# Strided attention by row classes modulo 8, with the mask added by TensorE

### What does this kernel compute?

```python
B, H, S, D = q.shape                      # 4, 8, 576, 64
scores = scale * np.matmul(q, k.transpose(0, 1, 3, 2))
rel = pos[:, None] - pos[None, :]
mask_local = (rel >= 0) & (rel < 32)
mask_strided = (rel >= 0) & (pos[None, :] % 32 == pos[:, None] % 32)
# heads 0..3 use mask_local, heads 4..7 mask_strided
scores = np.where(masks, scores, -1e9)
scores = scores - np.max(scores, axis=-1, keepdims=True)
attn = np.exp(scores)
attn = attn / (np.sum(attn, axis=-1, keepdims=True) + 1e-09)
attn_out = np.matmul(attn, v)
x = _moe_ref(attn_out as 2304 rows of 512, w_gate, w_output_gate, w1, w2)
return _moe2_ref(x, w_gate, w_val, w_out, rms_g)
```

### Which lines change?

A strided unit is now one of 8 row classes modulo 8 of a batch: 72 rows against 72 keys, its own q, k and v, with one load for each. A batch has 14 units instead of 12. The 72 by 72 mask keeps the keys with equal residue modulo 32. The masks are bf16, and TensorE adds them: two matmuls of a bf16 identity with the mask, each over two heads, start the accumulation that the scores then go into. VectorE takes the maximum straight from PSUM and ScalarE the exponentials from PSUM too, without sums; v has a column of ones (65 columns a head), so that the sums come out of the product with v. Scores run two units ahead instead of one, the q and k transposes four ahead instead of seven; load buffers are 7 deep. Loads of router weights and the first expert chunks move from the start into the last batch. Twelve matmuls on constants are issued before the first transposes.

```diff
-GROUPS = [6, 6, 5, 5, 5, 5]
-GROUP0 = [sum(GROUPS[:g]) for g in range(TILES)]
-UNITS = 2 * TILES
+CLASSES = 8
+CT = S // CLASSES
+UNITS = TILES + CLASSES
 NU = B * UNITS
-QKB = 6
+QKB = 7
+VB = 7
+LEAD = 4
+QK_AHEAD = QKB + LEAD - 1
+QSB = 4
+WARM = 12
+DV = DH + 1
 SCALE = DH ** -0.5
-NEG = -1e9
+NEG = -1e9 / SCALE
...
         def unit(j):
 
-            t = j % TILES
             if j >= TILES:
-                rows = GROUPS[t] * STEPS
-                return False, t, rows, rows, mask_stride
-            return True, t, QT, P, mask_first if t == 0 else mask_local
+                return False, j - TILES, CT, CT, mask_stride
+            return True, j, QT, P, mask_first if j == 0 else mask_local
+
+
+        def class_rows(ap, i):
+
+            return ap.rearrange("o h (i c) d -> c i (o h) d", c=CLASSES)[i]
...
             def load_qk(b, j, w, wait=True):
-                local, t, *_ = unit(j)
-                h0 = 0 if local else HL
-                rows = [pinned(src[b, h0:h0 + HL, t * QT:(t + 1) * QT, :].rearrange("o h p d -> p (o h) d"))
-                        for src in (q, k)]
+                local, t, nq, _, _ = unit(j)
+                if local:
+                    rows = [src[b, 0:HL, t * QT:(t + 1) * QT, :].rearrange("o h p d -> p (o h) d") for src in (q, k)]
+                else:
+                    rows = [class_rows(src[b, HL:H, :, :], t) for src in (q, k)]
+                rows = [pinned(src) for src in rows]
                 if wait:
 
                     sp.wait_ge(qkT_ready, w - (QKB - 1))
                 for n in range(2):
-                    dst = qk_in[:, j % QKB, n, :].rearrange("p (h d) -> p h d", h=HL)
+                    dst = qk_in[0:nq, j % QKB, n, :].rearrange("p (h d) -> p h d", h=HL)
                     sp.dma_start(dst, rows[n]).then_inc(qk_loaded[j % QKB], 16)
 
             def load_v(b, j, n, wait=True):
                 local, t, _, nk, _ = unit(j)
                 if local:
-                    rows = [v[b, 0:HL, key0(t):key0(t) + P, :].rearrange("o h p d -> p (o h) d")]
+                    rows = v[b, 0:HL, key0(t):key0(t) + P, :].rearrange("o h p d -> p (o h) d")
                 else:
-                    rows = [v[b, HL + h, :, :].rearrange("o (i r) d -> r (o i) d", r=STRIDE)
-                            [GROUP0[t]:GROUP0[t] + GROUPS[t]] for h in range(HL)]
-                rows = [pinned(src) for src in rows]
+                    rows = class_rows(v[b, HL:H, :, :], t)
+                rows = pinned(rows)
                 if wait:
 
-                    sp.wait_ge(attn_ready, n - 3)
-                if local:
-                    dst = v_in[:, j % 4, :].rearrange("p (h d) -> p h d", h=HL)
-                    sp.dma_start(dst, rows[0]).then_inc(v_loaded[j % 4], 16)
-                else:
-                    for h in range(HL):
-                        sp.dma_start(v_in[0:nk, j % 4, h * DH:(h + 1) * DH], rows[h])\
-                          .then_inc(v_loaded[j % 4], 16)
+                    sp.wait_ge(attn_ready, n - VB + 1)
+                sp.dma_start(v_in[0:nk, j % VB, :, 0:DH], rows).then_inc(v_loaded[j % VB], 16)
...
+            for j in range(1, UNITS - VB + 1):
+                loads(lambda o: ONE(B - 1), (B - 1) * UNITS + j, j, qk=j + QK_AHEAD < UNITS)
+                if 2 <= j < 6:
+                    early_half(*divmod(j - 2, 2))
+                if j == 6:
+                    for n, src in enumerate((w_gate, w_eom)):
+                        sp.dma_start(gates[:, :, n * E:(n + 1) * E], src.rearrange("(c p) e -> p c e", p=P))\
+                          .then_inc(gates_in, 16)
+                    sp.dma_start(g_row[:, :], rms_g.rearrange("(o d) -> o d", o=1).to_broadcast([P, D]))\
+                      .then_inc(gates_in, 16)
+            rows_stored(2)
+            for t in range(2 * MTT):
+                load_x(t)
...
             def copy_qkT(j, w, first=False):
 
-                local, t, *_ = unit(j)
+                local, t, nq, _, _ = unit(j)
                 act.wait_ge(qkT_ready, w + 1)
                 if not first:
 
-                    act.wait_ge(scores_ready, w - 6)
-                src = ps[:, j % 2, 0:4 * QT]
-                if local:
-                    dst = qk_local[:, :, t * QT:(t + 1) * QT]
-                    src = src.rearrange("p (c s) -> p c s", c=4)
-                else:
-                    n = QT // STRIDE
-                    dst = qk_stride[:, :, :, t * n:(t + 1) * n]
-                    src = src.rearrange("p (c i r) -> p c r i", c=4, i=n)
+                    act.wait_ge(scores_ready, w - QSB + 1)
+                src = ps[:, j % 2, 0:4 * nq].rearrange("p (c s) -> p c s", c=4)
+                dst = qk_local[:, :, t * QT:(t + 1) * QT] if local else qk_class[:, t % QSB, :, :]
                 act.activation(dst, src, ACT.Copy).then_inc(qkT_copied, 1)
...
             def exps(j, n, first=False):
                 _, _, nq, nk, _ = unit(j)
-                r = j % 2
                 act.wait_ge(max_ready, n + 1)
                 if not first:
 
                     act.wait_ge(probsT_ready, n - 1)
-                    act.wait_ge(rinv_ready, n - 1)
                 for ch in range(HL):
-                    head = ch % 2 * 2 + ch // 2
-                    last = act.activation(probs[0:nq, r, ch, 0:nk], masked[0:nq, r, ch, 0:nk], ACT.Exp,
-                                          bias=neg_max[0:nq, r, ch:ch + 1],
-                                          accum_out=sums[0:nq, r, head:head + 1])
+                    at = ch % 2 * 2 * P
+                    last = act.activation(probs[0:nq, j % 2, ch, 0:nk],
+                                          ps[0:nq, 2 + 2 * (j % 2) + ch // 2, at:at + nk], ACT.Exp,
+                                          bias=neg_max[0:nq, j % 2, ch:ch + 1], scale=SCALE)
                 last.then_inc(probs_ready, 1)
...
-            def mask_max(j, n, first=False):
-                _, _, nq, nk, mask = unit(j)
+            def row_max(j, n):
+                _, _, nq, nk, _ = unit(j)
                 r = j % 2
                 dve.wait_ge(scores_ready, n + 1)
-                if not first:
+                if not (isinstance(n, int) and n < 2):
 
                     dve.wait_ge(probs_ready, n - 1)
                 src = ps[0:nq, 2 + 2 * r:4 + 2 * r, :].rearrange("p b (c n) -> p (b c) n", c=2)[:, :, 0:nk]
-                dve.scalar_tensor_tensor(masked[0:nq, r, :, 0:nk], src, SCALE,
-                                         mask[0:nq, 0:nk].unsqueeze(1).to_broadcast([nq, HL, nk]),
-                                         ALU.mult, ALU.add).then_inc(scores_masked, 1)
-                dve.wait_ge(scores_masked, n + 1)
-                dve.tensor_reduce(neg_max[0:nq, r, :], masked[0:nq, r, :, 0:nk], AX.X, ALU.max,
-                                  negate=True).then_inc(max_ready, 1)
+                dve.tensor_reduce(raw_max[0:nq, r, :], src, AX.X, ALU.max, negate=True).then_inc(raw_max_ready, 1)
+                dve.wait_ge(raw_max_ready, n + 1)
+                dve.tensor_scalar(neg_max[0:nq, r, :], raw_max[0:nq, r, :], SCALE, None, ALU.mult)\
+                   .then_inc(max_ready, 1)
...
             def normalise(j, n):
                 _, _, nq, _, _ = unit(j)
                 r = j % 2
                 dve.wait_ge(attn_ready, n + 1)
+                heads = ps[0:nq, 7, 0:HL * DV].rearrange("p (h d) -> p h d", h=HL)
+                dve.tensor_scalar(sums[0:nq, r, :].unsqueeze(2), heads[:, :, DH:DV], 1e-9, None,
+                                  ALU.add).then_inc(sum_ready, 1)
+                dve.wait_ge(sum_ready, n + 1)
+                dve.reciprocal(rinv[0:nq, r, :], sums[0:nq, r, :]).then_inc(rinv_ready, 1)
                 dve.wait_ge(rinv_ready, n + 1)
                 if not (isinstance(n, int) and n < 2):
 
                     dve.wait_ge(x_stored[r], stores_before(j, n))
-                dve.tensor_tensor(x_out[0:nq, r, :].rearrange("p (h d) -> p h d", h=HL),
-                                  ps[0:nq, 7, 0:HL * DH].rearrange("p (h d) -> p h d", h=HL),
+                dve.tensor_tensor(x_out[0:nq, r, :].rearrange("p (h d) -> p h d", h=HL), heads[:, :, 0:DH],
                                   rinv[0:nq, r, :].unsqueeze(2).to_broadcast([nq, HL, DH]),
                                   ALU.mult).then_inc(attn_copied, 1)
...
             def transpose_qk(b, j, w, first=False):
+                _, _, nq, _, _ = unit(j)
                 pe.wait_ge(qk_loaded[j % QKB], b * (32 * UNITS // QKB) + (j // QKB + 1) * 32)
                 if not first:
 
                     pe.wait_ge(qkT_copied, w - 1)
                 for n in range(2):
                     for pair in range(2):
-                        col = (n * 2 + pair) * QT
-                        last = nc.tensor.transpose(ps[:, j % 2, col:col + QT],
-                                                   qk_in[:, j % QKB, n, pair * P:(pair + 1) * P],
-                                                   ident[0:QT, 0:QT])
```

(165 more changed lines are left out.)

23 lines of the change are left out of this document (7 added, 16 removed).

### What did one profiled run look like?

How to read it: one execution, slowest core, us unless ns; L and a number is a source line. 1 busy time by engine, 2 the same in 40 slices (tenths; PEclk the granted TensorE clock), 3 DMA queues, 4 the chain that set the end, 5 groups by cost and what they waited for, 6 DMA issues and landing times.

```text
span 1050.2 us, 16518 instructions
## 1 busy us (share of the span) xinstructions
PE 983.0 (94%) x5258; PEld 865.7 (82%) x5259; DVE 468.0 (45%) x761; ACT 347.2 (33%) x918; POOL 220.9 (21%) x230
## 2 busy tenths in 40 slices
PE   7999998745999999999994899999999999999998
PEld 6888887624888888888883799999999999999997
DVE  3666668569163364662701553333333333332323
ACT  4555554322444444444442321211211211211111
POOL 1111111105455555554632100000000000000000
PEclk9999999986999999999998799999999999999999
DMA  8454443607353453561711300000000000000000
GB/s 204 109 133 100 110 111 113 205 22 256 135 170 120 160 200 120 200 206 43 224 46 45 116 5 23 35 11 21 30 10 20 30 10 20 30 0 0 31 1 30
DMA packets 95265, 90.70 MB, mean 86 GB/s; under 512 B 66240, under 2 KB 66240, under 8 KB 95232
## 3 DMA queue, kind: packets, MB, share of 16 engines
q1 hardware_dynamic: 84736, 67.68, 21.2%
q0 software_dynamic: 6896, 16.02, 4.9%
q10 hardware_dynamic: 3600, 6.57, 1.6%
HBM read 74.23 MB, written 16.00 MB: 86 GB/s over the span
## 4 chain that ended last, share of the span: by engine, by line
PE 88%; DVE 5%; ACT 2%; DMA 2%; issue 1%; SPq 1%; POOL 0%; ACTq 0%; DVEq 0%; POOLq 0%
PE ps L1476 29%; PE ps L1494 14%; PE ps L1399 13%; PE ps L1383 13%; PE ps L1258 4%; PE ps L1236 4%; PE ps L1246 3%; PE ps L1214 2%; PE ps L1411 2%; PE ps L1362 1%; ACT probs L652 1%; PE ps L1308 1%; PE ps L1453 1%; SPq L364 1%; DVE arena L972 1%
## 5 line engine op out<-in xcount | busy, mean ns | idle before, releaser
L1476 PE MATMUL ps<-n_t,arena 128*128 (+1 forms) x1728 | 315.0, 337 | 1.4 <-DVE n_t L1140 1.4
L1476 PEld LDWEIGHTS ps<-n_t,arena 128*128 128x128 f32 x1728 | 305.3, 189 | 8.2 <-DVE n_t L1140 1.8
L1494 PE MATMUL ps<-arena,u_split 128*128 128x512 f32 x648 | 164.0, 397 | 0.9 <-DVE u_split L1153 0.9
L1383 PE MATMUL ps<-arena,x_t 128*128 x600 | 146.2, 400 | 6.0 <-POOL x_t L544 3.5
L1399 PE MATMUL ps<-arena,h_t 128*128 x600 | 146.7, 399 | 3.5 <-POOL h_t L553 3.5
L969 DVE CAST arena<-stage 128x2048 fp32r<-128x2048 f32 x39 | 65.8, 1687 | 176.2 <-PE ps L1399 171.6
L1494 PEld LDWEIGHTS ps<-arena,u_split 128*128 128x128 f32 x648 | 119.7, 188 | 24.2 <-ACT u_split L821 1.3
L1383 PEld LDWEIGHTS ps<-arena,x_t 128*128 128x128 f32 x600 | 113.3, 192 | 29.4 <-issue 6.6
L1399 PEld LDWEIGHTS ps<-arena,h_t 128*128 128x128 f32 x600 | 111.7, 190 | 29.4 <-issue 6.8
L1146 DVE TENSOR_TENSOR act_u<-act_u,ps 128x384 f32<-128x384 f32 x72 | 39.8, 552 | 184.9 <-ACT act_u L810 184.9
L553 POOL TENSOR_TENSOR h_t<-h_raw_t,h_t 128x512 fp32r<-128x512 f32 x50 | 89.4, 1791 | 129.8 <-ACT h_raw_t L746 129.4
(11 more groups left out here) (151 smaller groups left out, 928.5 us busy)
## 6 DMA issues: line engine op xcount, KB each, us to landing
stage<-in_moe_w_dram SPq DMA_DIRECT2D x32, 1024.0 KB, 5.1
y_slots<-y_out ACTq DMA_DIRECT2D x25, 256.5 KB, 2.7
qk_in<-in_q_dram SPq DMA_DIRECT2D x48, 96.0 KB, 2.4
qk_in<-in_k_dram SPq DMA_DIRECT2D x48, 96.0 KB, 2.7
x_g<-x_rows SPq DMA_DIRECT2D x18, 256.0 KB, 3.4
out_dram<-o_buf SPq DMA_DIRECT2D x18, 256.0 KB, 2.0
v_in<-in_v_dram SPq DMA_DIRECT2D x24, 128.0 KB
stage<-in_moe_w_gate_dram SPq DMA_DIRECT2D x3, 1024.0 KB, 5.1
```

What stands on the lines that cost most here:

```text
L1383: last = mm_(ps[:, f, :], x_t[:, pa, cc, :], arena[:, bass.ds(off + col, 512)], start=cc == 0 and n == 0, stop=cc == KD - 1 and n == 2)
L1476: last = mm_(ps[:, 2 * n + j % 2, 0:MT], arena[:, col:col + P], rows, start=cc == 0 and i == 0, stop=cc == KD - 1 and i == 2)
L1494: last = mm_(ps[:, 4 + t, :], u_split[:, j % 2, pa, t * P:(t + 1) * P], arena[:, at + pb * CH:at + pb * CH + 512], start=j == 0 and i == 0 ...
```

### What were the times without the change?

| | before |
|---|---|
| median of 3 runs | 1052.04 us |
| profiled execution | 1051.8 us |
| span of its profile | 1050.2 us |
| PE busy | 983.0 us (94%) |
| DVE busy | 468.0 us (45%) |
| ACT busy | 347.2 us (33%) |
| chain that ended last, share of PE | 88% |

### What was predicted before the run?

TensorE was taken to bound the attention: batches of 49 us instead of 45 add 16 us over four, 9 us are given back, net +7 us, so 1059 us, range 1046 to 1069; slower 0.63.

### What happened to the run time?

The edit cost 1.4% of the run time.

| | before | after |
|---|---|---|
| median of 4 runs | 1051.78 us | 1066.14 us |
| ratio after / before | | 1.0138, 95% interval 1.0125 to 1.0151 |
| span of the profile | 1050.2 us | 1064.9 us |
| PE busy | 983.0 us | 1005.5 us |
| DVE busy | 468.0 us | 464.8 us |

A forecast was written before the change was run, and what follows sets the result against it.

The forecast's parts named there:

- the price of the mask matmuls: Attention, on TensorE: adding the mask by matmuls costs 0.25 us a local unit and 0.2 us a strided unit.
- What bounds the stage: Attention: TensorE is the limit, busy 48.40 of 50 us; work taken from VectorE and ScalarE is off the path.
- Row classes: Strided units of the attention: 72 rows take 2.9 us without masks, 8 a batch, where strided units took about 3.7.
- The 9 us given back: Attention: some 5 us of TensorE idle, 1 to 2 us at the start, perhaps part of a store's wait at the end.
- a store's 6.95 us at the end: End of the attention: a store holds the last units up for 6.95 us; perhaps part of it comes back.
- The other side: Attention: masks hide behind fp32 weight loads, 72-row runs scale fully, batch 46 us, end stalls go; about 1044 us; faster 0.22.

### Why the prediction had the right direction and half of the size

The forecast was 1059 us, 7 us slower, with 1046 to 1069 us as the range; measured were 1066.14 us, 14.4 us slower, inside the range. The step that failed is the price of the mask matmuls: 12.4 us were forecast and they took 18.2 us of TensorE's time. The time given back was put too high as well.

**What bounds the stage: right.** The forecast held that TensorE is the limit of the attention and that work taken from VectorE and ScalarE gains nothing. With the change, TensorE is busy for 49.42 of the 50 us from 50 to 100 us, while VectorE does 26.70 us of work instead of 30.38 and ScalarE 18.93 instead of 26.52, and the kernel is slower.

**Main cause: the mask matmuls on TensorE's path. Right as a mechanism, mis-sized.** Two matmuls a unit that add the mask now stand ahead of the scores. The forecast gave them 0.25 us a local and 0.2 us a strided unit, 3.1 us a batch. Start to start they take 0.56 and 0.38 us; as the q and k transposes ahead of them take 0.13 us less, the net is about 0.43 and 0.24 us, or 4.6 us a batch. With the mask alone put back on VectorE the kernel took 1050.08 us, 16 us less, at 0.9986 times the time before (0.9967 to 1.0004); with the mask matmuls alone added to the kernel before it took 1069.42 us, 1.0160 times the time before (1.0132 to 1.0187). The two runs isolate them, from both sides, and agree: over the four batches the mask matmuls add 18.2 us to TensorE's busy time in either kernel (181.6 to 199.8 and 181.5 to 199.7 us), and the logits start 16.6 and 16.0 us later, since about 2 us fall into time in which TensorE was idle. Forecast were 12.4 us.

**Why they cost more: TensorE's level.** In both kernels' profiles the attention runs at the lower of TensorE's two levels, 1.2 of 2.4 GHz, but for some 6 us behind the twelve matmuls on constants. There a local mask run takes 0.31 to 0.32 us and eight score matmuls 0.62; later they take 0.56 and 1.11. The forecast had read the granted clock's 1.00 as full clock and priced, as an estimate, a kind of matmul of which it had no row; its 0.25 us for a local unit is below even the 0.31 us of the upper level. The level is read from durations here: the kernel after shows 0.50, the one before 1.00, and a run of local scores takes 1.11 us in both. The Trainium skill, page "TensorE: Matmul & The Clock Gate", Part 1, states that back-to-back matmuls of N columns start N / 1.2 GHz apart at the lower level and N / 2.4 GHz + 2.5 ns at the upper one; for 256 columns that makes, as an estimate from its figures, 213 and 109 ns, a difference of about 104 ns a matmul. In the difference this trace agrees roughly: (0.56 - 0.31) / 2 = 125 ns. The matmuls themselves are further apart than the formula gives, 280 and 155 ns, weight loads included.

**Row classes: close.** Without the masks the forecast was 8 x 2.9 + 6 x 3.8 = 46 us a batch against 45, so 4 us in all for the eight classes. A middle batch of classes with the mask on VectorE takes 45.5 us, against 45.4 and 46.4 before. The work per class shrank (scores 0.70 us, transposes of the exponentials 0.49, values 0.95, where 90 rows took 0.86, 0.62 and 1.18), but there are eight classes for six old units, 8 x 2.74 = 22 us against 21.6, with 0.61 us for the q and k transposes of a class and 0.78 for those of a 96-row tile. A run of scores takes 0.70 us with 72 rows, 0.86 with 90 and 1.00 with 108, about as its rows, and the rows of a batch are 576 in either layout. Fewer keys a row bring nothing here.

**The 9 us given back: too high.** The forecast took off 5 us of TensorE's idle time, 1 to 2 us at the start and part of a store's 6.95 us at the end. From the first scores to the logits TensorE's idle time fell from 11.4 to 7.2 us, 4.2 us in all. In the kernel after, whose scores run two units ahead, it no longer waits for exponentials in the last batch, where it had waited 1.16, 0.73 and 0.78 us. The start gave nothing back by its waits: the first scores begin 0.5 us later, and the first batch holds 2.3 us of idle time in either kernel. What it did gain is a term that the forecast does not have, 2.6 us of upper clock level (the first batch takes 45.72 us with the constant matmuls and 48.34 without). And the store at the end holds TensorE up for longer than before, 2.21 + 0.53 + 0.15 us instead of 1.92, as three units' values follow it instead of one. The expert chunks that are loaded beside it were not the place to get this back: with the chunks held until the stores had landed, the logits started 2.3 us earlier, then TensorE waited 6.26 us for x loads, and the kernel took 1071.99 us.

**First and last batch.** With all of the change but the mask matmuls, the first batch takes 41.1 us against 46.75, and the last one, to the router's logits, 58.1 against 54.3. That looks like a gain at the start which is lost at the end, but most of it is work counted in another batch. Before, with seven tiles of lookahead, the last batch has six tiles fewer to transpose than a middle one, two more units' values and one more run of transposed exponentials: -6 x 0.78 + 2 x 1.18 + 0.62 = -1.7 us. In the kernel with classes it has two tiles fewer, three more values and two more runs: -2 x 0.78 + 3 x 0.95 + 2 x 0.49 = +2.3 us. That is 4.0 us of difference, and 3.8 were measured. In the first batch the same count (+0.1 against -3.8 us) explains 3.9 of the 5.7 us; the rest is about what the upper level saves. No run shows a gain or a loss from the loads that moved into the last batch.

Together, at the logits: the mask matmuls +18.2 us of TensorE's time, all its other work +0.1, idle time -4.2, a start later by 0.5, which makes 14.6 us. Forecast were +12.4 for the masks and +4 - 9 = -5 for all the rest, 7.4 us. So the masks miss by 5.8 us and the rest, -3.6 instead of -5, by 1.4. Within the rest two errors cancel in part by luck: less came back than 9 us, and the classes, with the saving of the upper level beside them, cost next to nothing instead of 4.

**The other side did not come.** It had the mask matmuls hide behind the fp32 weight loads and both stalls go. Of a mask run's 0.56 us, 0.13 came back at the transposes ahead of it, and the stall at the end grew.

### What carries over to other kernels?

Where TensorE is the limit, an elementwise step moved onto it costs nearly its full start-to-start time (here 0.43 of 0.56 us in a local unit), however idle it leaves the other engines; price a new kind of matmul at the level at which the stage really runs. Read that level from the start-to-start time of a matmul that appears at both, not from the clock column alone. When a change alters how far a pipeline looks ahead, the same stretch of a loop no longer holds the same work: count the instructions in it before reading a gain at the start or a loss at the end.

### What did the runs show of the hardware that was not expected?

- The granted clock column read 1.00 from 50 to 150 us both before the change and without the constant matmuls, and 0.50 with them, while the same matmuls took the same time (scores of a local unit 1.11 us, mask run 0.56 us). In these profiles the column is 1.00 until the first drop appears in the records, and that 1.00 says nothing of the level.
- Behind the constant matmuls, 5.09 us back to back, TensorE was at the upper level; without them it was not. It fell back at about 13 us, after a stretch (7 to 13 us) in which it had been busy for 3.59 of 6.00 us, with one wait of 1.69 us. The attention behind it, with TensorE busy for 49.42 of 50 us by its records, never brought the upper level back. The Trainium skill, page "TensorE: Matmul & The Clock Gate", Part 1, states that the throttled state is the default and that activity releases it; the rise behind the constant matmuls agrees. Why the fp32 work does not raise the level is open.
- One execution of the changed kernel without the constant matmuls took 1022.79 us, 45 to 48 us less than the other three, with a mean granted clock of 0.96 where they read 0.974 to 0.977. A stretch of the attention at the upper level would be an explanation, but this execution wasn't profiled, so it stays a guess.
- A run of four fp32 transposes takes 0.78 us up to a following fp32 matmul and 0.64 us up to a following bf16 one, so a bf16 run between fp32 ones costs 0.13 us less than its own time. Why is open.
